# Pad rows in front of each expert's region, block tables ahead of GpSimd's subtractions, and products of ones ahead of two expert stages

### What does this kernel compute?

```python
def _moe2_ref(x, expert_emb, tau, w1, w2):
    N, D, E, F = (3072, 320, 8, 1024)          # from the setup
    xn = x / (norm(x) + 1e-06)
    en = expert_emb / (norm(expert_emb) + 1e-06)
    logits = xn @ en.T / tau
    expert_idx = argmax(logits, axis=1)
    probs = softmax(logits)
    gate_w = probs[arange(N), expert_idx]
    for e in range(E):
        mask = expert_idx == e
        h = maximum(x[mask] @ w1[e], 0.0)
        out[mask] = gate_w[mask, None] * (h @ w2[e])
```

### What does the change do?

- Pad rows: 128 of them are written at fixed places in front of each region, early, and the rows of a region start behind them. The last block of a region ends at its last row, so it overlaps the block before it (or the pads). The rows that it repeats get a row number out of bounds by a new VectorE addition in each block (`bump`), which takes the place of a ScalarE copy.
- Tables: the first rows of blocks are the minimum of two values. GpSimd waits for the tables before it makes the low parts of one w2.
- ScalarE: in `results3` the square is taken from PSUM and ahead of the copy to `tokens`; for the last block a square root of a dummy precedes it, and the real root comes ahead of the copy. GpSimd waits for the copies before it scatters.
- TensorE: 5 products of ones before the first expert stage and 28 before the second (`spin`).

```diff
-        def fill_gaps(eng, first_e, last_e):
-
-            eng.wait_ge(gap_pads_in, 1)
-            for e in range(first_e, last_e):
-                first = eng.value_load(pad_i[0:1, e:e + 1], min_val=0, max_val=E * REGION)
-                eng.dma_start(x_sorted2[ds(first, 128), :], padrow[:, :]).then_inc(gap_pads, 16)
...
                 if n == E + RING:
-                    fill_gaps(sp, 0, E // 2)
                     sp.wait_ge(rows2_ready[1], 32)
...
             def results3(r):
 
+                last = isinstance(r, int) and r == E - 1
                 for b in range(BPE):
+                    if last and b == BPE - 1:
+                        nc.scalar.activation(emb_n[:, 1:2], emb_n[:, 0:1], ACT.Sqrt)
                     act.wait_ge(yb_ready, BPE * r + b + 1 + 1)
                     nc.scalar.activation(raw3[:, b, :], bank[5 + b][:, DM:YW], ACT.Copy)
+                    act.wait_ge(sq3_ready, BPE * r + b + 1)
+                    nc.scalar.activation(square[:, :], bank[5 + b][:, 0:DM], ACT.Square, accum_out=norm[:, b:b + 1]).then_inc(sq3_ready, 1)
+                    if last and b == BPE - 1:
+                        roots3(r)
                     nc.scalar.activation(tokens[:, ds(BPE * r + b, 1), 0:DM].rearrange("p a d -> p (a d)"), bank[5 + b][:, 0:DM], ACT.Copy).then_inc(yb_done, 1)
-                    act.wait_ge(yb_done, BPE * r + b + 1 + BPE)
-                    act.wait_ge(sq3_ready, BPE * r + b + 1)
-                    nc.scalar.activation(square[:, :], tokens[:, ds(BPE * r + b, 1), 0:DM].rearrange("p a d -> p (a d)"), ACT.Square, accum_out=norm[:, b:b + 1]).then_inc(sq3_ready, 1)
...
-                nc.scalar.activation(ids[:, ds(i, 1)], rows[:, s, XROW - 2:XROW - 1], ACT.Copy)
                 nc.scalar.activation(weight[:, ds(i, 1)], rows[:, s, XROW - 1:XROW], ACT.Copy).then_inc(marks_done, 1)
...
-                load_rows(0, 0)
-                load_rows(1, 1)
+                act.wait_ge(row_ready, 1)
+                first = [act.value_load(tab2[0:1, 3, i:i + 1], min_val=0, max_val=E * REGION) for i in range(2)]
+
+                act.wait_ge(front_pads, 16 * E)
+                act.wait_ge(pads_written, 16)
+                act.wait_ge(scattered, 16 * G)
+                for i in range(2):
+                    row_loads(first[i], i)
...
+            act.wait_ge(pool_chain, 2)
+            act.wait_ge(cap_ready, 3)
+            for e in range(E):
+                nc.scalar.dma_start(x_sorted2[e * REGION:e * REGION + 128, :], padrow[:, :]).then_inc(front_pads, 16)
...
                 pool.wait_ge(w1_ready, 2 * n + 2)
                 pool.wait_ge(route3_done, r + 1 + 1)
+                pool.wait_ge(yb_done, BPE * (r + 2))
...
             scatter3(E - 1, E + RING - 1)
+            pool.wait_ge(tab_ready, 1)
             make_lo2(E + RING - 1)
-            pool.wait_ge(tab_ready, 1)
...
                 V.tensor_tensor(xT_lo[0:LOW, 2, 0:128], bank[2][0:LOW, 256:384], xT_hi[0:LOW, 2, 0:128], ALU.subtract).then_inc(x_done, 1)
+                V.tensor_tensor(ids[:, ds(i, 1)], rows[:, s, XROW - 2:XROW - 1], bump[:, ds(i, 1)], ALU.add).then_inc(ids_done, 1)
...
-            V.tensor_scalar(pad_i[:, :], offset[:, :], 1.0, None, ALU.add).then_inc(gap_pads_in, 1)
+            V.tensor_scalar(last_first[:, :], offset[:, :], -127.0, None, ALU.add)
...
-            link(V.tensor_scalar(tmpb[:, :], tmpb[:, :], 128.0, None, ALU.mult))
+            V.scalar_tensor_tensor(brow[:, :, :], bcmp[:, :, :], 2.0 ** 20, last_first[:, :].unsqueeze(1).to_broadcast([128, NB2, E]), ALU.mult, ALU.add)
+            link(V.tensor_scalar(tmpb[:, :], tmpb[:, :], 128.0, 128.0, ALU.mult, ALU.add))
+            link(V.tensor_reduce(first_f[:, :], brow[:, :, :], AX.X, ALU.min))
             link(V.scalar_tensor_tensor(tmpb[:, :], eb[:, :], float(REGION), tmpb[:, :], ALU.mult, ALU.add))
-            V.tensor_scalar(tab2[0:1, 3, :], tmpb[0:1, :], float(E * REGION), None, ALU.min).then_inc(row_ready, 1)
+            link(V.tensor_tensor(first_f[:, :], tmpb[:, :], first_f[:, :], ALU.min))
+            V.tensor_scalar(tab2[0:1, 3, :], first_f[0:1, :], float(E * REGION), None, ALU.min).then_inc(row_ready, 1)
+            link(V.tensor_tensor(tmpb[:, :], tmpb[:, :], first_f[:, :], ALU.subtract))
+            link(V.tensor_scalar(bump[:, :], tmpb[:, :], lane[:, 0:1], PAD_ID, ALU.is_gt, ALU.mult))
...
+            spin(bank[7], 5)
             experts1()
+            pe.wait_ge(route3_done, E + 1)
+            spin(bank[7], 28)
             pe.wait_ge(tab_ready, 1)
...
-    c["c_region"] = np.broadcast_to(REGION * e - 1, (128, E)).astype(f4)
+    c["c_region"] = np.broadcast_to(REGION * e + 127, (128, E)).astype(f4)
```

More of the change, by code:

```diff
@@ L270, in build @@
         offset = carve(128, [E])
-        pad_i = carve(128, [E], i32)
+        last_first = carve(128, [E])
+        first_f = carve(128, [NB2])
+        bump = carve(128, [NB2])
         brow = carve(128, [NB2, E])
@@ L351, in build @@
         choice3_ready, rank3_ready, route3_done = sem("choice3_ready"), sem("rank3_ready"), sem("route3_done")
-        gap_pads_in, gap_pads = sem("gap_pads_in"), sem("gap_pads")
+        front_pads, ids_done = sem("front_pads"), sem("ids_done")
         xh_ready, hh_ready = sem("xh_ready"), sem("hh_ready")
@@ L577, in experts1 @@
                     step3(e, e % 2)
-                roots3(E - 1)
                 exps3(E - 1)
@@ L583, in load_rows, with row_loads @@
             def load_rows(i, s):
-                first = act.value_load(tab2[0:1, 3, ds(i, 1)], min_val=0, max_val=E * REGION)
+                row_loads(act.value_load(tab2[0:1, 3, ds(i, 1)], min_val=0, max_val=E * REGION), s)
+            def row_loads(first, s):
                 src = x_sorted2[ds(first, 128), :]
@@ L604, in next_rows @@
                 act.wait_ge(marks_done, i - 1)
+                act.wait_ge(ids_done, i - 1)
                 load_rows(i, s)
@@ L638, in _ @@
             experts1()
[L639 to L644, removed]
             experts2()
@@ L831, in _ @@
                 pool.wait_ge(yb_done, BPE + G + b + 1)
+                pool.wait_ge(ids_done, b + 1)
                 if b > 1:
```

### Where does the old version spend its time?

The page is one execution under the profiler, slowest core; times in us unless marked ns, Lnnn a source line. Parts: engine busy times, 40 slices in busy tenths (PEclk is TensorE's granted clock), DMA queues, the critical chain, the costliest instruction groups (busy, mean ns, idle before and its releaser), DMA issues.

```text
span 832.5 us, 21421 instructions
## 1 busy us (share of the span) xinstructions
PE 732.9 (88%) x7336; PEld 645.3 (78%) x7338; DVE 448.5 (54%) x1220; ACT 276.9 (33%) x625; POOL 419.0 (50%) x573
## 2 busy tenths in 40 slices
PE   7988889987888878999999999089999999999994
PEld 3677768975766757999999998068988988988994
DVE  7799997657666672366556665713222222222231
ACT  3444321000000002567666676323333332333330
POOL 4677772537000003578787766502644775347530
PEclk9999999855555556999999999689999999999997
DMA  5666685799321162335545533364749667642310
GB/s 170 205 220 206 224 272 155 187 311 331 101 80 67 41 178 58 99 99 191 168 128 186 188 122 107 113 176 122 231 131 299 189 209 224 189 133 80 111 56 0
DMA packets 66155, 132.28 MB, mean 159 GB/s; under 512 B 14743, under 2 KB 48432, under 8 KB 64306
## 3 DMA queue, kind: packets, MB, share of 16 engines
q1 hardware_dynamic: 45346, 84.85, 32.5%
q0 software_dynamic: 9600, 35.85, 13.9%
q10 hardware_dynamic: 11152, 10.82, 4.7%
HBM read 94.23 MB, written 15.34 MB: 132 GB/s over the span
## 4 chain that ended last, share of the span: by engine, by line
PE 60%; DVE 20%; issue 9%; ACT 3%; POOL 3%; DMA 2%; DVEq 1%; SPq 0%; ACTq 0%; POOLq 0%
PE bank L1552 10%; PE bank L1553 9%; PE bank L1554 9%; PE bank L1513 5%; PE bank L1579 3%; PE bank L1580 3%; PE bank L1581 3%; PE bank L1670 3%; DVE mlstm_arena L879 2%; PE bank L1445 2%; PE bank L1652 2%; PE bank L1651 2%; DVE routing_arena L1040 2%; PE bank L1489 2%; PE bank L1584 1%
## 5 line engine op out<-in xcount | busy, mean ns | idle before, releaser
L1552 PE MATMUL bank<-w_hi,hT_hi 128*128 (+1 forms) x440 | 141.2, 321 | 5.9 <-DVE hT_lo L1154 3.4
L1553 PE MATMUL bank<-w_lo,hT_hi 128*128 (+1 forms) x440 | 137.4, 312 | 0.0
L1554 PE MATMUL bank<-w_hi,hT_lo 128*128 (+1 forms) x440 | 137.1, 312 | 0.0
L789 POOL TENSOR_TENSOR w_lo<-w_raw,w_hi 128x320 fp32r<-128x320 f32 x128 | 109.0, 882 | 17.8 <-ACT w_hi L525 16.8
L758 POOL TENSOR_TENSOR w_lo<-w_raw,w_hi 128x256 fp32r<-128x256 f32 x128 | 94.8, 771 | 33.1 <-DMA w_hi<-w_raw 29.9
L1552 PEld LDWEIGHTS bank<-w_hi,hT_hi 128*128 128x128 f32 x440 | 83.3, 189 | 8.5 <-issue 8.4
L731 POOL DMA_INDIRECT routing_arena<-x_rows,routing_arena x24 | 23.3, 972 | 128.5 <-DVE routing_arena L1142 107.4
L1553 PEld LDWEIGHTS bank<-w_lo,hT_hi 128*128 128x128 f32 x440 | 83.4, 189 | 0.0
L1554 PEld LDWEIGHTS bank<-w_hi,hT_lo 128*128 128x128 f32 x440 | 83.3, 189 | 0.0
L1229 DVE TENSOR_TENSOR xT_lo<-bank,xT_hi 128x256 fp32r<-128x256 f32 x31 | 13.2, 425 | 113.4 <-ACT xT_hi L597 109.9
L1154 DVE SCALAR_TENSOR_TENSOR hT_lo<-bank,hT_hi 128x384 fp32r<-128x384 f32 x64 | 35.7, 558 | 69.5 <-ACT hT_hi L540 67.6
(11 more groups left out here) (271 smaller groups left out, 1759.7 us busy)
## 6 DMA issues: line engine op xcount, KB each, us to landing
w_raw<-in_moe_w SPq DMA_DIRECT2D x16, 1280.0 KB, 6.8
w_raw<-in_moe_w SPq DMA_DIRECT2D x16, 1024.0 KB
w_hi<-w_raw POOLq DMA_DIRECT2D x8, 1280.0 KB, 6.8
turn_arena<-in_moe_w2t SPq DMA_DIRECT2D x12, 768.0 KB, 7.5
w_raw<-in_moe_w SPq DMA_DIRECT2D x32, 256.0 KB
w_hi<-w_raw POOLq DMA_DIRECT2D x8, 1024.0 KB, 8.2
routing_arena<-x_sorted ACTq DMA_DIRECT2D x31, 160.0 KB
w_hi<-w_raw POOLq DMA_DIRECT2D x16, 256.0 KB, 8.9
```

The source lines that it names most:

```text
L789: last = nc.gpsimd.tensor_tensor(w2_part(w2_lo, n)[:, k, :], w2_raw[:, k, :], w2_part(w2_hi, n)[:, k, :], ALU.subtract)
L1552: T.matmul(dst, a_hi, b_hi, start=first, stop=False)
L1553: T.matmul(dst, a_hi, b_lo, start=False, stop=False)
L1554: return T.matmul(dst, a_lo, b_hi, start=False, stop=last)
```

### How fast was the old version?

| | us |
|---|---|
| time, median of 3 runs | 836.4 |
| the three runs | 833.1, 884.54, 836.4 |
| the profiled execution's own time | 834.51 |
| its span | 832.5 |
| its mean granted TensorE clock | 0.875 of full |

### What was predicted before the run?

It took the serial chain between the expert stages, with TensorE idle, as the bound to shorten: 7.4 + 2.4 + 0.7 = 10.5 us off 836.4 gives 825.9 us, range 820.5 to 831.5.

### Did it help?

Change in run time: -1.3%.

The kernel after takes 824.87 us (median of 4 runs, 823.39 to 849.51) against 836.17 us for the kernel before (median of 4), a ratio of 0.9871 with a 95% interval of 0.9832 to 0.9911. The forecast was 825.9 us, with a range of 820.5 to 831.5. Its profiled execution took 823.39 us and spans 821.2 us, 11.3 less than the one before. Some executions of any of these kernels run longer, above all in the first routing; the ratios leave them out, and where a profile comes from one, only the lengths of later stretches are read from it.

A forecast was written before the change was run, and what follows sets the result against it.

The forecast's parts named there:

- the earlier start of the second stage: Between the expert stages: rows arrive near 535.1, tables are done near 534.2, so TensorE starts 7.4 us earlier.
- less 6.9 and 1.7, plus 1.0: Chain between stages: 6.9 us off the held multiply, 1.7 off ScalarE's reordering, about 1.0 added by three VectorE operations.
- a stretch that wasn't ending last: Pads written early, between the stages: they leave a stretch not ending last, and no gain was counted for them.
- the scatter's landing as the next limit: Between the stages: loads of rows can't start before the last scatter, ended about 530.4, has landed some 2 us later.
- ScalarE's 1.7 us: End of first stage: square root's table load (1.28 us) before the last result, its copy (about 0.4) behind the root.
- The 2.4 us of a warm start: Start of second stage: 28 products of ones fill the wait, saving 2.0 us on products and 0.4 on transposes.
- The 0.7 us of the first expert stage: Start of first stage: five products of ones may give 0.7 us, since its first 2.5 us run cold.
- a forecast of 10.5 us less: Whole kernel: 7.4 us earlier start, 2.4 and 0.7 us from products of ones, 10.5 us off in sum.
- The way to a slower time: Second stage: GpSimd's 6.56 us hold first blocks' subtractions and 31 blocks pay 0.2 each: about 838.7 us; no separate chance.
- The 6.2 us that I gave it: Second stage, in the slower case: each of 31 blocks pays 0.2 us for the new VectorE operation, 6.2 us added.

The follow-up runs named there:

- the version with the earlier load: Kernel after with 33 products of ones for the 28, 6 more before the first block's first product, and first rows fetched before reading the second row number: 826.4 us, one time.

### Why was the prediction right, and where it was right by luck?

**The main cause is that GpSimd's eight subtractions no longer hold VectorE.** Between the expert stages TensorE waits for a serial chain. In the kernel before a multiply of 31 elements on VectorE started at 531.56, while GpSimd's last scatter ran, and ended at 538.69, with the subtractions of GpSimd that follow that scatter. In the kernel after, where GpSimd waits for the tables, the operation at the same place takes 0.42 us. With this order alone undone (GpSimd subtracts right behind its last scatter again) another operation was held for 7.35 us, the kernel took 1.0004 times the kernel before, and the wait between the stages was 22.1 us as before (22.0) instead of 15.2.

**The size of this step was nearly right, but its shares were not.** I put the earlier start of the second stage at 7.4 us and it is 6.8. On VectorE's own chain the working held: 18.6 us less 6.9 and 1.7, plus 1.0, puts the row numbers at 11.0 us after the last product, and they came at 10.9. But I said that the pad rows leave "a stretch that wasn't ending last", and gave them nothing, while they were next in line. With GpSimd's order alone the row numbers came 7.0 us earlier and the first transpose only 2.7, since the loads of rows waited until the pads, written at places known only late, had landed. Both reorderings without the pads gave a wait of 17.95 us, 4.1 us less than before; the pads at fixed places bring it to 15.2, though alone they lengthen it by 1.9: 1.0 by their table operations and 0.9 between row numbers and first load, of which a second register read accounts for about 0.6. So I gave the reorderings too much and the pads too little, and the errors cancel only because one change holds both: that is luck. The step that failed is that what isn't ending last now doesn't matter: the held multiply had hidden the pads' landing, and I didn't follow the pads to where they land. I had the scatter's landing as the next limit (first load at about 12 us after the last product); it is not binding. The first load left at 12.53, and reading one row number less ahead of it brings it to 11.96 and the wait to 14.6, so that register read is the 0.6 us by which 7.4 was too much.

**ScalarE's 1.7 us were right.** With its order alone changed the wait was 1.78 us shorter, and the last choice of rows came at 5.3 us behind the last product instead of 7.0.

**The 2.4 us of a warm start were wrong for the profile of after.** The reasoning was that 28 products of ones fill the wait and so the products start at the full clock. They do bring the clock up, 3 to 4 us after they begin, but they end 1.5 to 1.8 us ahead of the first transpose, and a pause of 1.5 us follows the transposes. In two of three profiles of the kernel after the first products ran at the half clock again (for 5.9 us in one), and the first block took 8.45 and 8.58 us, against 8.16 before and 7.5 to 9.0 in the seven profiles without the 28; in the third it took 5.78. With more ones, so that they fill the pauses on both sides of the transposes, it took 5.79 and 5.80 in two profiles of two; the times of those kernels are not apart from the kernel after, so what the filling is worth in the end is not shown. The Trainium skill, in "TensorE: Matmul & The Clock Gate", section "What's actually happening", says that the half clock is the default and activity lifts it; these traces agree, and they differ from run to run, with 0.50 in one and 1.00 in another for the same instructions.

**The 0.7 us of the first expert stage were right in sum.** Between the profiles of before and after, the five products of ones save 1.8 us of half clock there and delay the transposes by 0.9, which I hadn't counted: 0.9 net. Over fourteen profiles, seven with the five ones and seven without, the net gain lies between 0.7 and 2.4 us.

**The rest of the 11.3 us is not shown to come from the change.** 6.8 of the wait and 0.9 of the five ones are 7.7. Two expert steps of 24.3 us instead of 25.0 (1.3 us) and a last block of 18.5 us instead of 20.0 (1.5 us) are the larger parts of the other 3.6. Both lengths turn up in kernels with and without the change: 25.0 in all but two profiles, 20.0 in before, in after without the five ones, in the version with the earlier load, and in the kernel before with GpSimd waiting only for the row numbers. So a forecast of 10.5 us less, summed from 7.4, 2.4 and 0.7, met 11.3, but only some 7.7 of it happened for the reasons given, and differences that may be chance filled up the rest. The interval of the measured ratio (7.4 to 14.0 us) holds both.

**The way to a slower time was wrong.** It had GpSimd's subtractions hold the first blocks' VectorE work. They do run beside it (531.75 to 538.34), but that operation, whose first source is in PSUM, takes 0.42 us every time. The new addition in each block does meet them. The 6.2 us that I gave it don't show: from the second to the last block the kernels with it took 251.25 to 252.89 us and those without 251.37 to 252.35:

```profile
L1236 DVE TENSOR_TENSOR routing_arena<-routing_arena x31: 140/142/837, 534.9 to 795.0; 128x1 f32 x28, 128x1 int32<-128x1 f32 x3
...
L1234 DVE TENSOR_TENSOR xT_lo<-bank,xT_hi x31: 423/425/426, 534.4 to 794.5; 128x256 fp32r<-128x256 f32 x31
```

(columns: times, then shortest, median and longest ns.) The addition, with both inputs in SBUF, takes 837 ns at worst, the subtraction from PSUM never more than 426. In the Trainium skill, "SBUF — State Buffer", section "Who interferes with whom", a VectorE operation contends with GpSimd's reads if it has two inputs in SBUF, or in the mode that a multiply by one constant can enter, and not if it has at most one SBUF input outside that mode. By that rule the blocks' subtractions were safe, and the traces agree.

### What carries over to other kernels?

When one long link is removed from a serial chain, work out when every other thing that the end of the chain waits for is complete, landings of DMAs included: here the 6.9 us of a held operation were worth 2.7 until the pad rows were moved too. Where others wait for small VectorE work, let GpSimd wait by a semaphore for that work before it starts a row of operations, and weigh a wait on the whole table against one on its first entry: with GpSimd waiting for the row numbers alone, the rest of the tables came 4.9 us later. Products of ones kept TensorE's clock up in two profiles of two where they filled the pauses up to the work, and in one of four where they left pauses of 1.5 to 1.8 us, so a forecast of their gain should be a range from zero.

### What did the runs show of the hardware that I had not expected?

- **One VectorE operation can be held through a whole row of GpSimd operations.** The Trainium skill, in "SBUF — State Buffer", section "Who interferes with whom", says of VectorE's modes that use both ports that whoever comes first has the shared pair "for the whole instruction" and the other is blocked. In the expert stage the operations with two SBUF inputs look the same, with waits of about one subtraction: they take 0.42 to 0.69 us beside subtractions of 0.7, and a reduction with one input 0.18.

```profile
512.52 0.68 DVE L1165 TENSOR_TENSOR routing_arena<-routing_arena 128x24 f32<-128x24 f32 x1
```

  Yet in four kernels (before, before with ScalarE's order alone, before with the pads alone, after without GpSimd's order) an operation that started during the last scatter, with the subtractions right behind it, took 7.13, 7.12, 7.36 and 7.35 us, all eight of them. With the subtractions started by a signal from VectorE no operation took more than 0.86. In the kernel after, an operation at the same point of the last scatter, but with no subtraction behind it, took 0.42. So in these runs the long hold came only with scatter and subtractions together. But that is not enough for it: in the expert stage eight subtractions also start right behind an indirect DMA of GpSimd, there one that gathers rows, and the VectorE operation with two SBUF inputs that starts during it took 0.72 to 0.81 us in 69 cases of 70, and 1.50 in the other (14 profiles). In before, for one:

```profile
389.78 0.95 POOL L731 DMA_INDIRECT routing_arena<-x_rows,routing_arena  x1 [0.30 <-ACT w_hi L533]
...
390.14 0.77 DVE L1167 TENSOR_TENSOR routing_arena<-routing_arena 128x24 f32<-128x24 f32 x1
...
390.74 6.58 POOL L758 TENSOR_TENSOR w_lo<-w_raw,w_hi 128x256 fp32r<-128x256 f32 x8
```

  Whether it is the scatter instead of the gather, the moment of the start (0.46 us into it instead of 0.34 to 0.41) or something else, and why VectorE is then held so long, is open.
- **The same instructions find TensorE at either clock.** After the same ones and the same pauses, to within 0.3 us, the first block took 8.45, 8.58 and 5.78 us in the kernel after, and 7.12 in the one without the five ones of the first stage. A difference of 2.7 us in a stretch like this is no evidence from one profile.
